# Storing kept weight blocks during the weight split, one load for raw blocks, and an earlier place for the first ring loads

## The edit

Kept blocks are stored one at a time, in an order by the unit that holds them, with a wait on w_split: 33 of 54 between the stage loads instead of 15, and the rest one before each of the next 21 prepared stores instead of three or six at the head of a piece. The raw blocks 11, 12 and 22 of a piece, loaded by three issues before, come in one load to one place with one semaphore (the arrays are reordered on the host to suit), and the place of odd pieces changes from piece 10 on instead of 12. The first five ring loads stand behind 28, 30, 32, 34 and 37 prepared stores instead of 35, 38, 41, 44 and 46. After them two prepared stores follow each ring load, instead of two or, after each third, one.

```
--- before.py
+++ after.py
@@ -286,15 +286,11 @@
             return (early_v_loaded[a], DMA) if a < EARLY else (v_loaded, DMA * (a - EARLY + 1))
 
 
-        def raw_block(piece, b):
-            if b == 2 or piece % 2 == 0 or piece >= PIECES_1:
-                return raw[:, b, :]
-            return (raw_temp if piece < 12 else raw_split)[:, (0, 1, 2, 2)[b], :]
-
-        def raw_signal(piece, b):
-            if b == 2:
-                return raw21_loaded, DMA * (piece + 1)
-            return raw_loaded[piece % 2][(0, 1, 2, 2)[b]], DMA * (piece // 2 + 1)
+
+        def raw_set(piece):
+            if piece % 2 == 0 or piece >= PIECES_1:
+                return raw[:, 0:3, :]
+            return (raw_temp if piece < 10 else raw_split)[:, :, :]
 
         def x_hi(par, j):
             return x_tile[:, par, 0, j, :]
@@ -311,7 +307,7 @@
 
 
         stage_loaded = [sem(f"stage_loaded{b}") for b in range(3)]
-        raw_loaded = [[sem(f"raw_loaded{half}{b}") for b in range(3)] for half in range(2)]
+        raw_loaded = [sem(f"raw_loaded{half}") for half in range(2)]
         raw21_loaded = sem("raw21_loaded")
         raw2_loaded = [sem(f"raw2_loaded{b}") for b in range(4)]
         kept_in_stored, kept_out_stored = sem("kept_in_stored"), sem("kept_out_stored")
@@ -396,12 +392,24 @@
                 place = w2_out[ORDER_2.index(i), :, piece - PIECES_1 - 8, :, :]
             return place
 
+        def kept_at(n):
+
+            if n < 24:
+                return n // 2, 1 + n % 2
+            if n < 36:
+                return n - 24, 3
+            return (n - 24, 1) if n < 42 else (12 + (n - 42) // 2, 2 + n % 2)
+
+        def kept_unit(piece, i):
+            return piece // 2 + 6 * (i == 3) if piece < 12 else piece - 12 + 6 * (i != 1)
+
         def kept(piece, i):
 
+            c = kept_unit(piece, i)
             if piece < 12:
-                unit_at, at = (val_at if piece % 2 else gate_at)(piece // 2 + 6 * (i == 3)), 2 * P * (i != 1)
+                unit_at, at = (val_at if piece % 2 else gate_at)(c), 2 * P * (i != 1)
             else:
-                unit_at, at = out_at(piece - 12 + 6 * (i != 1)), 2 * P * (i == 3)
+                unit_at, at = out_at(c), 2 * P * (i == 3)
             return weights[:, unit_at:unit_at + 2 * U].rearrange("p (l n) -> p l n", l=2)[:, :, at:at + 2 * P]
 
 
@@ -454,28 +462,32 @@
             def load_v(a):
                 sp.dma_start(v_of(a), v[a, :, :]).then_inc(v_signal(a)[0], DMA)
 
-            def load_raw(piece, b):
-                sp.dma_start(raw_block(piece, b), pieces[piece, b, :, :]).then_inc(raw_signal(piece, b)[0], DMA)
-
-            def store_kept(piece):
-                for i in KEPT:
-                    done = kept_in_stored if piece < 12 else kept_out_stored
-                    sp.dma_start(operand_place(piece, i), kept(piece, i).bitcast(F32)).then_inc(done, DMA)
+            def load_raw(piece):
+                three = pieces[piece, 0:3, :, :].rearrange("b p n -> p b n")
+                sp.dma_start(raw_set(piece), three).then_inc(raw_loaded[piece % 2], DMA)
+
+            def load_raw21(piece):
+                sp.dma_start(raw[:, 3, :], pieces[piece, 3, :, :]).then_inc(raw21_loaded, DMA)
+
+            def store_kept(n):
+                piece, i = kept_at(n)
+                sp.wait_ge(w_split, 3 * kept_unit(piece, i) + 3)
+                done = kept_in_stored if piece < 12 else kept_out_stored
+                sp.dma_start(operand_place(piece, i), kept(piece, i).bitcast(F32)).then_inc(done, DMA)
 
             def store_prepared(at):
                 piece, i = made_of(at)
                 more = piece + 1 < PIECES_1
                 if more and i == PREP_1[0]:
                     sp.wait_ge(prep_split, 4 * piece)
-                    if piece == 12:
+                    if piece == 10:
                         sp.wait_ge(val_done, TILES * C1)
-                    for b in (0, 1, 3):
-                        load_raw(piece + 1, b)
+                    load_raw(piece + 1)
                 sp.wait_ge(prep_split, at + 1)
                 buf, done, _ = prep_buffer(at)
                 sp.dma_start(operand_place(piece, i), buf.rearrange("p (l n) -> p l n", l=2)).then_inc(done, DMA)
                 if more and i == PREP_1[-1]:
-                    load_raw(piece + 1, 2)
+                    load_raw21(piece + 1)
 
             def load_ring(p, n):
                 now = load_index(p, n)
@@ -542,21 +554,19 @@
             load_qk(4)
             for u in range(3, 3 * C1):
                 load_stage(u)
-                c = u // 3
-                if u % 3 == 2 and c >= 7:
-                    store_kept(c - 7)
-            stored = 5
+                if u % 3 == 2:
+                    for n in range(u - 5, u - 2):
+                        store_kept(n)
+            stored = 3 * C1 - 3
             sp.wait_ge(w_split, 3 * C1)
-            for b in (0, 1, 3, 2):
-                load_raw(0, b)
+            load_raw(0)
+            load_raw21(0)
             prepared = 0
-            for upto, n in ((35, 0), (38, 1), (41, 2), (44, 3), (46, 4)):
+            for upto, n in ((28, 0), (30, 1), (32, 2), (34, 3), (37, 4)):
                 while prepared < upto:
-                    if prepared % 4 == 0:
-                        for _ in range(2 if prepared < 16 else 1):
-                            if stored < PIECES_1:
-                                store_kept(stored)
-                                stored += 1
+                    if stored < len(KEPT) * PIECES_1:
+                        store_kept(stored)
+                        stored += 1
                     store_prepared(prepared)
                     prepared += 1
                 load_ring(0, n)
@@ -565,7 +575,7 @@
                 for n in range(RING if p == 0 else 0, n_loads(p)):
                     load_ring(p, n)
                     if p == 0 and prepared < MADE_1:
-                        for _ in range(min(2 if n % 3 else 1, MADE_1 - prepared)):
+                        for _ in range(min(2, MADE_1 - prepared)):
                             store_prepared(prepared)
                             prepared += 1
                     if p and n == 0 and second(p - 1):
@@ -614,17 +624,17 @@
 
             def prepare(piece):
 
-                b11, b12, b21, b22 = (raw_block(piece, b) for b in range(4))
+                b11, b12, b22 = (raw_set(piece)[:, b, :] for b in range(3))
+                b21 = raw[:, 3, :]
                 first = piece < PIECES_1
                 for n, i in enumerate(PREP_1 if first else PREP_2):
                     at = made(piece, n)
-                    for b in {5: (0, 1) if first else (1,), 7: (3,) if first else (), 4: (2,) if first else (),
-                              1: (0,), 2: (2,), 3: (3,)}.get(i, ()):
-                        if first:
-                            loaded_raw, count = raw_signal(piece, b)
-                            pool.wait_ge(loaded_raw, count)
-                        else:
-                            pool.wait_ge(raw2_loaded[b], DMA * (piece + 1 - PIECES_1))
+                    if first and i == 5:
+                        pool.wait_ge(raw_loaded[piece % 2], DMA * (piece // 2 + 1))
+                    if first and i == 4:
+                        pool.wait_ge(raw21_loaded, DMA * (piece + 1))
+                    if not first and i in (1, 5, 3, 2):
+                        pool.wait_ge(raw2_loaded[{1: 0, 5: 1, 3: 2, 2: 3}[i]], DMA * (piece + 1 - PIECES_1))
                     if i in (5, 7, 6, 4):
                         pool.wait_ge(prep_split, at)
                         into, less, summed = {5: (b11, (b12, b11), 1), 7: (b12, (b22, b12), 2),
@@ -638,13 +648,13 @@
                         pool.wait_ge(done, DMA * used)
                     pool.tensor_copy(hi.bitcast(F32R), src).then_inc(prep_hi_ready, 1)
                     if not first and piece + 1 < PIECES and i in (6, 4):
-                        load_raw(piece + 1, {6: 0, 4: 3}[i])
+                        load_raw(piece + 1, {6: 0, 4: 2}[i])
                     pool.wait_ge(prep_hi_ready, at + 1)
                     pool.tensor_tensor(lo.bitcast(F32R), src, hi, op=ALU.subtract).then_inc(prep_split, 1)
                     if not first:
                         pool.wait_ge(prep_split, at + 1)
                         if piece + 1 < PIECES and i in (7, 4):
-                            load_raw(piece + 1, {7: 1, 4: 2}[i])
+                            load_raw(piece + 1, {7: 1, 4: 3}[i])
                         pool.dma_start(operand_place(piece, i).rearrange("p l n -> p (l n)"), buf).then_inc(done, DMA)
 
             for piece in range(PIECES):
@@ -1433,7 +1443,7 @@
             def add22(p, u):
                 dve.wait_ge(chain3_copied, units(p, u))
                 if p == 0 and u == 1:
-                    dve.wait_ge(prep_split, made(12))
+                    dve.wait_ge(prep_split, made(10))
```

(7 more changed lines are left out.)

## The computation

```
scores = scale * q_chunk @ k_chunk.T ; attn = softmax(scores) ; x = attn @ v_chunk      # 4608 tokens x 512
x = (sigmoid(x @ w_gate) * (x @ w_val)) @ w_out                                          # 512 -> 1536 -> 512
h = x @ w_in                                                                              # 512 -> 2048
g = where(h >= 1, h, where(h <= -1, 0, (h + 1)**2 / 4))
out = g @ moe2_w_out                                                                      # 2048 -> 512
```

## Where the time went without the edit

| | before |
|---|---|
| measured time, median of 3 | 1663.01 us (1659.99 to 1666.98) |
| profiled execution: its own time, span | 1657.41 us, 1655.6 us |
| granted TensorE clock over the span | 0.994 |
| TensorE matmuls busy | 1605.8 us, 97% |
| VectorE, ScalarE, GpSimd busy | 68%, 47%, 32% |
| DMA | 489.52 MB, mean 296 GB/s |
| first matmul that reads the ring | 194.5 us |

### Its profile

The page is one execution under the profiler, slowest core; times in us unless marked ns, Lnnn a source line. Parts: engine busy times, 40 slices in busy tenths (PEclk is TensorE's granted clock), DMA queues, the critical chain, the costliest instruction groups (busy, mean ns, idle before and its releaser), DMA issues.

```text
span 1655.6 us, 29236 instructions
## 1 busy us (share of the span) xinstructions
PE 1605.8 (97%) x11176; PEld 1569.6 (95%) x11176; DVE 1124.8 (68%) x1587; ACT 783.9 (47%) x1257; POOL 531.3 (32%) x758
## 2 busy tenths in 40 slices
PE   8999889999999999999999999999999999999999
PEld 7999888999999999999999999999999999999999
DVE  5544546776695779568636679579588588588584
ACT  2222333443453445344433566475575475565563
POOL 8857867664665566566400000000000000000000
PEclk9999989999999999999999999999999999999999
DMA  6888899999999999998976878777788678777674
GB/s 208 251 294 286 281 365 369 363 319 350 346 320 352 350 318 334 358 329 313 314 283 262 275 291 292 256 289 282 246 311 273 238 297 280 269 298 265 241 289 168
DMA packets 136075, 489.52 MB, mean 296 GB/s; under 512 B 14848, under 2 KB 56320, under 8 KB 106880
## 3 DMA queue, kind: packets, MB, share of 16 engines
q1 hardware_dynamic: 110032, 421.96, 72.6%
q0 software_dynamic: 12032, 37.76, 5.9%
q10 hardware_dynamic: 13872, 27.92, 4.9%
HBM read 406.32 MB, written 81.26 MB: 295 GB/s over the span
## 4 chain that ended last, share of the span: by engine, by line
PE 63%; DMA 12%; DVE 9%; issue 4%; POOL 3%; SPq 3%; ACT 1%; ACTq 0%; POOLq 0%; DVEq 0%
PE banks L827 12%; PE banks L829 12%; PE banks L828 12%; PE banks L849 9%; PE banks L850 8%; PE banks L851 8%; DVE split_lo L1527 3%; DMA tile_in<-v_dram 3%; DMA out_dram<-y 2%; DMA w_in_split<-prep_early 2%; DMA w_out_split<-prep_early 1%; DMA ring<-w_in_split 1%; DVE combo_lo L1410 1%; SPq L458 1%; SPq L463 1%
## 5 line engine op out<-in xcount | busy, mean ns | idle before, releaser
L827 PE MATMUL banks<-combo_hi,ring 128*128 128x384 f32 x1512 | 515.7, 341 | 21.4 <-DMA ring<-w_in_split 15.0
L829 PE MATMUL banks<-combo_hi,ring 128*128 128x384 f32 x1512 | 508.4, 336 | 0.0
L828 PE MATMUL banks<-combo_lo,ring 128*128 128x384 f32 x1512 | 507.9, 336 | 0.0
L849 PE MATMUL banks<-split_hi,ring 128*128 128x384 f32 x1092 | 367.6, 337 | 10.9 <-DVE split_lo L1527 10.6
L851 PE MATMUL banks<-split_hi,ring 128*128 128x384 f32 x1092 | 365.3, 334 | 0.0
L850 PE MATMUL banks<-split_lo,ring 128*128 128x384 f32 x1092 | 365.2, 334 | 0.0
L827 PEld LDWEIGHTS banks<-combo_hi,ring 128*128 128x128 f32 x1512 | 285.7, 189 | 27.3 <-DMA ring<-w_in_split 17.2
L828 PEld LDWEIGHTS banks<-combo_lo,ring 128*128 128x128 f32 x1512 | 285.8, 189 | 0.0
L829 PEld LDWEIGHTS banks<-combo_hi,ring 128*128 128x128 f32 x1512 | 285.5, 189 | 0.0
L1081 ACT ACTIVATE chain<-banks 128x384 f32<-128x384 f32 x324 | 156.5, 488 | 263.2 <-PE banks L829 261.7
L1527 DVE TENSOR_TENSOR split_lo<-g,split_hi 128x768 fp32r<-128x768 f32 x234 | 240.3, 1031 | 29.1 <-ACT split_hi L1158 27.2
(11 more groups left out here) (124 smaller groups left out, 2138.3 us busy)
## 6 DMA issues: line engine op xcount, KB each, us to landing
ring<-w_out_split SPq DMA_DIRECT2D x119, 1024.0 KB, 5.4
ring<-w_in_split SPq DMA_DIRECT2D x108, 1024.0 KB, 6.0
ring<-w_in_split SPq DMA_DIRECT2D x108, 768.0 KB, 7.6
ring<-w_out_split SPq DMA_DIRECT2D x35, 512.0 KB, 5.9
tile_in<-q_k_dram ACTq DMA_DIRECT2D x43, 384.0 KB, 6.5
w_in_split<-weights SPq DMA_DIRECT2D x36, 256.0 KB, 4.0
w_in_split<-prep_early SPq DMA_DIRECT2D x36, 256.0 KB, 3.8
x_raw<-x_scratch SPq DMA_DIRECT2D x6, 1536.0 KB, 9.4
```

What stands on the lines that cost most here:

```text
L827: pe.matmul(ps, w_lo, hi, start=first and k == 0, stop=False, skip_group_check=more)
L828: pe.matmul(ps, w_hi, lo, start=False, stop=False, skip_group_check=more)
L829: last = pe.matmul(ps, w_hi, hi, start=False, stop=k == 1, skip_group_check=more)
L849: pe.matmul(ps[:, j, :], w_lo, hi, start=first and k == 0, stop=False, skip_group_check=more)
```

## On the chip

Run time went down by 0.76%.

The change makes the kernel faster: 1650.86 us (median of 4, 1650.18 to 1653.36) against 1664.38 us (median of 4, 1659.99 to 1666.98), a ratio of 0.9924 with a 95% interval of 0.9899 to 0.9949, or 13.5 us. The profiled execution took 1653.36 us, with a span of 1651.6 us and a granted clock of 0.996; the one of before took 1657.41 us, faster than any timed run of that kernel. So the two traces, whose spans are 4.0 us apart, show less of the gain than the medians do.

The account below looks back on a forecast made before the run. TensorE, busy 97% of the span, sets the end, so only its idle or slow-clock time for want of weights can be saved. At most some 20 us less 4 gives about 16, from 1663 to 1647 us, range 1640 to 1658.

Parts of the forecast that it names:

- the waits at the first ring loads: Start of the first pass: TensorE waits 15.0 us for ring loads in six waits, longest 10.9 us, which can come back.
- the reduced clock behind them: Start of the first pass: TensorE's slow-clock stretches (granted clock about 0.59 and 0.83) cost another 4 to 6 us.
- small waits: Later ring loads: some small TensorE waits stay, 2 to 4 us, as more prepared stores stand between loads.
- about 28 stores to be out by 155 to 165 us: SyncE's queue before the first pass: 28 prepared stores out by then, four or five slots full when it starts.
- no harm from moving the kept stores into the weight split: Weight split: more stores run beside its loads, but GpSimd is about two units ahead of TensorE there.
- the place of the ring loads: SyncE's queue: order is the cause; first ring load moves behind 28 stores, the fifth behind 37 instead of 46.
- the faster stores as a help: Before the first pass: 18 kept stores leave the stretch; one raw issue replaces three, 2 to 3 us a piece.
- the 16 that the prediction had for the whole: Whole kernel: net gain of about 16 us, 20 less 4, from 1663 to 1647 us.
- 20 us to win: Start of the first pass: ring waits and slow clock together can give back at most some 20 us.
- the way to the other side: Middle of first pass: two stores per load wait for DMA, TensorE loses about 25 us, about 1669 us; slower 0.06.

## Review

### Why the time fell, and where the prediction was right and wrong

**The main cause.** The kernel got faster because the prepared operands of the first MLP are stored sooner, and the kept stores moved into the weight split give the larger part of it. With that part alone the kernel took 1651.71 us against 1664.92 us for the kernel before on the same chip (ratio 0.9923), as much as the whole change (0.9924). With the single raw load alone it took 1658.83 us (0.9957). With both, and the ring loads in their old places, it took 1640.34 us (0.9867, interval 0.9820 to 0.9914), 10 us less than the whole change by the medians. By the ratios the two parts give 0.77% and 0.43%, and together 1.33% with an interval of 0.86 to 1.80%: they add up within it.

**How it works, in the traces.** Between 84 and 172 us SyncE spent 24.4 us on issuing 36 kept stores and 23.2 us on 34 raw loads, in bursts at the head of each piece, and GpSimd's finished operand waited behind them. The first piece shows it. SyncE's queue in the kernel before (start, length, issues):

```profile
85.56 4.06 SPq L463 DMA_DIRECT2D w_in_split<-weights  x6
89.67 3.10 SPq L458 DMA_DIRECT2D raw_temp<-pieces_dram  x3
92.81 5.94 SPq L476 DMA_DIRECT2D w_in_split<-prep_x  x4
```

GpSimd in the same stretch (start, length, idle time before it in brackets):

```profile
87.64 0.74 POOL L643 TENSOR_TENSOR prep_x<-raw,prep_x 128x256 fp32r<-128x256 f32 x1
...
97.18 0.40 POOL L639 CAST prep_x<-raw 128x256 fp32r<-128x256 f32 x1 [3.37 <-DMA w_in_split<-prep_x]
```

The operand is ready at 88.38 us, its store goes out at 92.81 us, and GpSimd, which needs the buffer back for its fourth operand, stands still for 3.37 us. Waits of this kind in the kernel before, 84 to 190 us:

```profile
POOL prep_x L639 <- DMA w_in_split<-prep_x: 11.9, 3, 4.7
POOL prep_early L639 <- DMA w_in_split<-prep_early: 8.0, 5, 3.8
```

The same with the kept stores early, one raw load and the old ring places:

```profile
POOL prep_early L649 <- DMA w_in_split<-prep_early: 2.9, 2, 1.9
POOL prep_x L649 <- DMA w_in_split<-prep_x: 1.1, 1, 1.1
```

These waits go from 19.9 to 4.0 us, and the first ring load, still behind 35 prepared stores, goes out at 172.28 us instead of 188.48: 15.9 us and 16.2 us. With the kept stores early alone the waits are 4.0 us too, and the load goes out at 175.67 us.

**Issue time or bytes.** Whether the time that the issues take is the cause, or the bytes that the kept stores put in front of the prepared ones, was not separated. The 18 kept stores that left this stretch are 4.7 MB, which is some 16 us at the 292 GB/s of 84 to 172 us (an estimate), as much as was gained; the DMA engines were at 0.88 of their time there. And the single raw load, which takes away issue time and no bytes, left GpSimd's waits at 18.2 us and the first ring load at 188.39 us when it was made alone. Only beside the early kept stores did it go with an earlier first ring load, by 3.4 us. The Trainium skill, page "DMA: Bandwidth & Descriptors", section "Issuing engines are not separate DMA queues", says that the time a sequencer needs to initiate a DMA is usually small relative to the DMA itself. The trace agrees for a single one: a kept store took 0.51 to 0.55 us to issue and 4.1 us to land (medians). The 70 issues here took 47.6 us of one queue's time, and 37.5 us of the chain that ended last (35.7% of 105 us).

**What the prediction had right.** It said that the waits at the first ring loads (15.0 us in six, the longest 10.9 us) and the reduced clock behind them were what could come back, and that small waits would stay. It expected about 28 stores to be out by 155 to 165 us; they were out at 153.5 us, and the loads of all five slots were issued before the ring was first read at 192.7 us. It forecast 1647 us in a range of 1640 to 1658; measured was 1650.86. It expected no harm from moving the kept stores into the weight split: TensorE was busy 67.23 us from 20 to 90 us, against 66.14 us before.

**What it had wrong: the cause.** It named the place of the ring loads, behind 28 instead of 35 stores, as the cause, with the faster stores as a help. Beside the other two parts that place costs: without it 1640.34 us, with it 1650.86 us. The new place was worth something only where the stores were still slow: alone on the kernel before, it gave 1657.95 us (ratio 0.9950), 8 us of the 16 that the prediction had for the whole. It took the longest wait from 10.9 to 3.4 us, but the waits then summed to 17.3 us, against 15.0. What was put earlier in the queue put other transfers later. That the forecast came near is therefore luck in part: the two parts that it took for a help gave more than its whole sum by the medians, and the place that it took for the cause gave some of that back.

**The term that was mis-sized.** The prediction's sum had 20 us to win, less 2 to 4 us for small waits that stay. What stayed was 11.3 us of ring waits, about three times the upper figure, with the clock at 0.72 in one 10 us slice. It was named as the way to the other side (35 stores left for the pass, two behind each ring load, on full DMA engines) but was thought unlikely. It does occur; it just costs less than the other two parts give. Whether 20 us was an upper limit is not settled: the two parts alone gained 25.6 us by the medians on their chip (1665.98 and 1640.34), but the interval of their ratio reaches from 14 to 30 us.

**Why the new places cost 10 us.** The 10 us are those of the medians (ratios 0.9867 and 0.9924, whose intervals overlap by 0.0015); in the traces the second half of the first pass, its output part, begins 9.4 us earlier with the old places. From the 11th to the 21st ring load it took 47.6 us in the kernel with the old places, and 54.8 us after. Two things go with it. SyncE waits 14.0 us at the sixth ring load until a slot is free, and the stores behind it wait too; GpSimd then waits 12.2 us for a buffer. Its waits for buffers from 180 to 300 us in the kernel after:

```profile
POOL prep_early L649 <- DMA w_in_split<-prep_early: 20.6, 7, 12.2
```

And 35 instead of 26 stores are left for the pass, more densely. Five more stores ahead of the sixth ring load (1652.15 us) or the old density alone (1650.03 us) took nothing back that can be told from the scatter. Nine more stores ahead and the old density together, with the first ring loads still early, took back most of the first pass: from the first ring read to its output part it took 107.2 us, against 114.9 us after and 105.3 us with the old places. The median came back by half, to 1645.81 us (ratio 0.9899 against 0.9924, intervals that overlap). So the stores left for the pass, by their number, their density and the stretch in which the queue sat idle, explain most of the loss in the first pass in the traces, though not which of the three; whether the early first loads cost the remaining 5 us was not shown.

**What stays open.** In the traces the output part of the first pass begins 5.7 us earlier after the change than before, while the medians differ by 13.5 us. The rest of the span, behind that point, varied from 1338.3 to 1345.6 us among these kernels, though its instructions are the same, so a few us of a single trace can't be given to a part. Nor did the trace of the raw load alone show where its 6 us come from: its first ring load was no earlier and its ring waits were 16.4 us; its profiled execution (1663.46 us) was its slowest, and the profiled one of before (1657.41 us) faster than any timed run of that kernel. With the kept stores alone the output part began 8.0 us earlier than before, but 4.7 us of this was there already when the ring was first read (189.8 us against 194.5), and the other kernels with the same early stores, which first read it at 191.9 to 192.9 us, don't show that much. So of its 13 us the trace puts only 3.3 us into the first half of the pass, where both parts together saved 13.5 us (105.3 us against 118.8).

### What to carry to other kernels

Where one queue issues loads, stores and the returns of buffers in order, look first at what stands in front of the transfers that give buffers back, its issue time and its bytes, before moving the transfer that looks late. Here taking the others out of the way gained 1.3% (0.9 to 1.8%), and moving the late one forward as well left 0.8%. Don't take a share of the chain for the gain: the raw loads were 17.6% of it, and when they were joined alone the landing of stores took their place. Work that doesn't depend on the busy stretch (the kept stores) belongs where the queue waits anyway. A wait that goes away should be followed to the next full stretch of the DMA engines: the longest wait fell from 10.9 to 3.4 us with the ring loads alone moved, and the sum rose from 15.0 to 17.3 us.

### What the runs showed of the hardware

A full DMA share is not one rate. At shares of 0.96 to 1.05 the 10 us slices from 200 to 300 us moved between 321 and 414 GB/s in three traces (before, after, and with the old ring places); from 260 to 270 us it was 387 GB/s at 0.99 with the old ring places and 329 GB/s at 0.98 after:

```profile
250.00:260.00 10.00, 10.00 (x102) 9.65 (x102) 7.04 (x14) 3.91 (x8) 6.79 (x11) 1.00 1.05 414
260.00:270.00 10.00, 10.00 (x103) 9.64 (x102) 5.85 (x11) 4.99 (x11) 6.46 (x11) 1.00 0.99 387
```

These two slices are of the kernel with the old ring places. The Trainium skill, page "DMA: Bandwidth & Descriptors", section "Where 436 GB/s comes from", gives about 358 GB/s as the limit on the HBM side for a core, half of what an HBM stack gives. The slices don't agree with that as a ceiling for this program, which runs on one core: nearly all its traffic is between HBM and SBUF (406 MB read and 81 MB written of 490 MB), and 10 us of it went at 414 GB/s. What sets the rate at a full share was not shown.
